# Skipping the unused places of an expert list, and a scatter that is waited for elsewhere

### What is the reference?

```
logits = x @ w_gate                                  # 8 experts
local_gate = sigmoid(x @ w_local)
e = argmax(logits[s]) if s == 0 or local_gate[s] < 0.5 else the expert of token s - 1
h = relu(x[s] @ w1[e])                               # 512 -> 1024
out[s] = softmax(logits[s])[e] * (h @ w2[e])         # 1024 -> 512
```

### Which lines change?

Three edits, all in `experts`. First, `places` reads IN_USE of each place ahead of anything else and puts the whole body under a branch on it, on every engine. Second, POOL's `stored` is gone: POOL no longer waits for its scatter, and DVE waits for the scatter's own semaphore `stored` ahead of `index`. So that the first tile has a count to wait for, POOL begins the block with a DMA of one number (4 bytes, from `consts` to a place in `x_heads`, which nobody reads any more). Third, SP waits for the last scatter at the end of its program, where POOL did before.

```
-def experts(nc, ctx, sorted_dram, counts, consts, w1, w2, out, stage, first_loaded):
+def experts(nc, ctx, sorted_dram, counts, consts, w1, w2, out, stage, first_loaded, first_mark):
...
         with eng.Fori(0, E // 2) as j:
             for par in range(2):
-                body(j, par)
+                with eng.If(entry(eng, IN_USE, 2 * j + par) > 0):
+                    body(j, par)
...
             load_rows(total, 0)
             sp.wait_ge(s["rows_loaded"], 16 * total + 16)
+            sp.wait_ge(s["stored"], 16 * total + 16)
             sp.sem_inc(s["weights_go"], 1)
...
-            pool.sem_inc(s["result_free"], 1)
+            pool.dma_start(first_mark, consts[0:1, 0:1]).then_inc(s["stored"], 16)
...
-                def stored(g):
-
-                    pool.wait_ge(s["stored"], 16 * g + 16)
-                    pool.sem_inc(s["result_free"], 1)
-
                 with pool.If(n > 0):
                     maybe_low2(0)
                     store(before)
                     maybe_low2(1)
-                    stored(before)
...
                 with pool.If(n > 1):
                     with pool.Fori(1, n) as i:
                         store(before + i)
-                        stored(before + i)
...
-                    dve.wait_ge(s["result_free"], g + 1)
+                    dve.wait_ge(s["stored"], 16 * g + 16)
...
-                    stage, first_loaded)
+                    stage, first_loaded, x_dram[0, 0:1, 0:1])
```

More of the change, by code:

```diff
@@ L1419, in experts @@
     names = ("w1_loaded1 w1_hi w1_lo w2_hi w2_lo rows_loaded x_turned xt_hi xt_lo tag_taken "
-             "first_done relu_a relu_b h_turned ht_hi ht_lo second_done result_ready stored result_free "
+             "first_done relu_a relu_b h_turned ht_hi ht_lo second_done result_ready stored "
              "pool_go weights_go")
```

### What did one profiled run look like?

One profiled execution on the slowest core, in us unless ns is written; L12 is line 12 of the kernel. 1 busy time (PEld: TensorE's weight loads), 2 busy tenths in 40 slices (PEclk: granted clock), 3 DMA queues, 4 the chain that ended last, 5 costly groups with the idle time before them and its releaser, 6 DMA issues. The chain is left out here.

```text
span 1274.0 us, 23890 instructions
## 1 busy us (share of the span) xinstructions
PE 1168.8 (92%) x7459; PEld 1051.3 (83%) x7460; DVE 785.7 (62%) x1501; ACT 567.0 (45%) x1022; POOL 535.4 (42%) x596
## 2 busy tenths in 40 slices
PE   6999999999999999997889999999718999799994
PEld 5999999999999999996778979888616788578783
DVE  4888888988888888896532634436235523443431
ACT  4666666666666666662412223222014411432320
POOL 6777777777777777753100010100013510440400
PEclk9999999999999999998899999999858999899997
DMA  5121221212111121102301020110057421531110
GB/s 188 44 65 56 65 65 47 65 56 65 39 63 62 59 65 61 31 9 75 95 1 38 1 75 0 55 64 6 32 162 264 172 83 40 207 107 37 34 41 21
DMA packets 49546, 86.39 MB, mean 68 GB/s; under 512 B 8110, under 2 KB 20526, under 8 KB 49520
## 3 DMA queue, kind: packets, MB, share of 16 engines
q1 hardware_dynamic: 39264, 52.49, 13.2%
q0 software_dynamic: 5952, 19.95, 4.6%
q10 hardware_dynamic: 4304, 13.64, 2.9%
HBM read 69.77 MB, written 17.33 MB: 68 GB/s over the span
## 5 line engine op out<-in xcount | busy, mean ns | idle before, releaser
L618 DVE TENSOR_SCALAR_CACHE_REDUCE probs<-scores 128x1152 f32<-128x1152 f32 x144 | 195.5, 1357 | 62.1 <-PE scores L472 61.1
L472 PE MATMUL scores<-k_t,q_t 128*128 128x384 f32 x960 | 202.0, 347 | 1.4 <-DVE probs L618 1.3
L570 ACT ACTIVATE probs<-probs,neg_max 128x1152 f32<-128x1152 f32 x144 | 181.8, 1262 | 0.0
L594 ACT CAST pt_h<-ring 128x384 fp32r<-128x384 f32 x288 | 138.9, 482 | 73.7 <-PE ring L479 67.9
L495 PE MATMUL acc<-pt_h,v_parts 128*128 128x256 f32 (+1 forms) x576 | 169.4, 316 | 0.6 <-DVE pt_l L684 0.6
L479 PE MATMUL ring<-consts,probs 128*128 128x128 f32 x1296 | 165.3, 273 | 0.7 <-DVE pt_l L684 0.7
L472 PEld LDWEIGHTS scores<-k_t,q_t 128*128 128x128 f32 x960 | 161.0, 189 | 2.2 <-DVE probs L618 2.1
L495 PE MATMUL acc<-pt_l,v_parts 128*128 128x256 f32 (+1 forms) x576 | 157.2, 295 | 0.0
L328 POOL TENSOR_TENSOR pt_l<-mid,pt_h 128x384 fp32r<-128x384 f32 x144 | 145.4, 1010 | 12.0
L479 PEld LDWEIGHTS ring<-consts,probs 128*128 128x128 f32 x1296 | 146.3, 141 | 2.4 <-DVE pt_l L684 1.8
L684 DVE TENSOR_TENSOR pt_l<-ring,pt_h 128x384 fp32r<-128x384 f32 x288 | 145.8, 548 | 0.0
(11 more groups left out here) (194 smaller groups left out, 2523.7 us busy)
## 6 DMA issues: line engine op xcount, KB each, us to landing
w_raw<-moe_w POOLq DMA_DIRECT2D x10, 1024.0 KB, 6.8
k_nat<-k SPq DMA_DIRECT2D x32, 288.0 KB, 2.8
v_nat<-v SPq DMA_DIRECT2D x32, 288.0 KB, 2.8
q_nat<-q SPq DMA_DIRECT2D x32, 256.0 KB, 2.9
w_raw<-moe_w ACTq DMA_DIRECT2D x3, 2048.0 KB, 10.2
rows_in<-sorted_tokens SPq DMA_DIRECT2D x23, 257.0 KB, 2.7
x_in<-x_heads SPq DMA_DIRECT2D x18, 256.0 KB, 3.3
x_heads<-x_pair SPq DMA_DIRECT2D x16, 256.0 KB, 2.3
```

Source lines behind the costliest of these rows:

```text
L472: mm = nc.tensor.matmul(scores[:, c, 0:CK], q_t[par][:, side, t * P:(t + 1) * P], k_t[par][:, c * CK:(c + 1) * CK], start=(i == 0), stop=( ...
L570: nc.scalar.activation(probs[n % 3][:], probs[n % 3][:], ACT.Exp, bias=neg_max[:, n % 3:n % 3 + 1], scale=-1.0, accum_out=row_sum[:, n:n + ...
L594: nc.scalar.copy(pt_h[:, 3 * c:3 * c + 3, n * P:(n + 1) * P], ring[c][:, 0:CK].rearrange("p (i r) -> p i r", i=3)).then_inc(s["high_done"], 1)
L618: nc.vector.tensor_scalar(probs[n % 3][:], scores[:, :, 0:CK], -0.5 * DH ** -0.5, None, ALU.mult, ALU.min, accum_out=neg_max[:, n % 3:n % ...
```

### What were the times without the change?

| | us |
|---|---|
| median of 3 runs | 1278.07 |
| lowest and highest | 1275.68, 1281.27 |
| span of the profiled execution | 1274.0 |
| the experts' block in it, from its barrier on | 948.8 to 1274.0 |
| busy in the span: PE, DVE, ACT, POOL | 1168.8, 785.7, 567.0, 535.4 |
| mean granted TensorE clock | 0.957 of full speed |

### Faster or slower?

| | before | after |
|---|---|---|
| median, us | 1277.88 (7 runs, 1273.22 to 1281.27) | 1269.73 (7 runs, 1268.53 to 1271.33) |
| span of the profiled execution, us | 1274.0 | 1269.1 |
| experts' block, from its barrier to the end, us | 325.2 | 317.6 |

The account below looks back on a forecast made before the run. Bound by PE's matmul chain between places, POOL's table reads and drain at the end, a w1 wait in the middle, and the start. -9.4 + 0.4 - 0.15 + 0.85 + 0.45 = -7.85, from 1278.07 to 1270.2 us; range 1266.0 to 1275.5.

Parts of the forecast that it names:

- The end: Program end: POOL skips its wait and most table entries, so its drain starts sooner; -9.4 us, bounds 9.0 to 10.4.
- the lower bound of 9.0: Program end: the gain in us if POOL's drain can't begin before the last scatter has landed.
- Place 2: Start of place 2: PE's extra entry, with a tenth of cover at most, makes it pause; +0.85 us.
- Place 4: Start of place 4: PE, otherwise running without a gap, pauses for its extra entry; +0.85 us, bounds 0 and 0.85.
- place 5: Start of place 5: PE's extra entry, partly covered by its sequencer's lead; +0.45 us, bounds 0 and 0.45.
- Place 3: Middle, PE's wait for w1: POOL on time starts the train 1.0 us sooner; with place 2's 0.85, -0.15.
- Place 1: Start of place 1: PE's extra entry hides under its wait for the next rows; 0, bounds 0 and 0.45.
- The start: Block start: SP's extra entry and branch delay the first rows' request by 0.75 us; +0.4, bounds 0 and 0.75.
- the starts eat it: Rival: place-start delays at upper bounds, no gain from POOL, smaller gain at the end; 1272.4 us, chance 0.16.
- the skips stall: Rival: POOL's two skips at the end each wait for instructions, 5.2 us more; 1275.4 us, chance 0.06.
- the end doesn't count: Rival: measured time doesn't follow POOL's last instructions, so only the losses are left; 1279.6 us, chance 0.05.
- this rival's price: Clock rival: new PE pauses at five place starts lower the clock, about 2.7 us each; 1286.0 us, chance 0.03.

Follow-up runs that it names:

- The branches alone: Kernel before with only the IN_USE branch added on every engine, POOL's waits kept; 1274.47 against 1277.51 us, ratio 0.9978.
- the waits alone: Changed kernel without any IN_USE branch, waits moved from POOL to DVE and SP; 1275.05 us, ratio 0.9973 against the kernel before.
- one branch for each round: Changed kernel with one IN_USE branch per round of two places, on POOL and DVE only; 1268.64 against 1278.21 us, ratio 0.9914.

### Why the prediction held

The time came out at 1269.7 for 1270.2. That the two lie within half a us is partly luck: two things are missing from the sum, and they stand behind this list. By its own steps:

- **The end, -9.4 (9.0 to 10.4).** Measured -9.5 in all five profiles that have both edits and POOL's branch at every place. The branches alone give 6.65 and the moved wait 2.61. The drain was the longer one, as taken: 2.76 us in all seven profiles with the waits moved, 2.68 in the four with POOL's waits. It is 2.76 with the waits alone too, where the scatter had landed 6.4 us before the drain began (1265.5, 1271.9), so those 0.08 us don't come from the scatter under way. It doesn't wait for the landing: in the run with one branch for each round it began at 1262.6, 1.3 us ahead of the landing, and the span ended at 1265.6, where landing and a whole drain behind it would have made 1266.6. That rules out the lower bound of 9.0. An empty place cost 0.9 us (two entries 0.9 apart; 0.83 by the run with one branch for each round), forecast 0.85.
- **Place 2, +0.85.** 0.78, shown by leaving PE's branch out (0) and by doubling it (1.55).
- **Place 4, +0.85, and place 5, +0.45.** 0.73 and 0.30. The cover of an odd place is 0.48; I had 0.45. The entry's price was taken too high, 0.85 for 0.78. And 0.45 as the loss was a slip: an entry of 0.85 less a cover of 0.45 leaves 0.40.
- **Place 3, -1.0.** Measured -1.0 in every run with the waits moved, and by the way that was forecast: POOL on time, a shorter tag copy. Together with place 2 the forecast was -0.15, and counted from result 8 w1's low parts are done after 19.07 us instead of 19.30, so -0.23. The branches alone leave that at 19.25. ACT's extra entry, costed at nothing, does have an effect where POOL waits (0.6 us sooner, alone), but POOL's own entry takes it back.
- **Place 1, absorbed.** Where PE waits for the next rows, as it did in the two profiles from which the change is read (0.55 us, and 0.80 with the change), the interval into place 1 is 13.3 to 14.3 us and shows nothing of the branch. In two profiles it didn't wait for them: 12.51 us in the second one before and 12.80 in the second one of the changed kernel, 0.3 more, as in place 5. So it is absorbed in some executions and costs 0.3 in others.
- **The start, +0.4 (0 to 0.75).** SP's request comes 0.74 us later. The first tag copy begins 9.37, 9.60, 9.22, 9.30 and 9.23 us behind the barrier in the five profiles with SP's branch, and 9.26, 9.05, 8.99, 9.01, 8.62 and 8.47 in the six without. The means are 9.34 and 8.90, so the term is about 0.4, but executions of the same start differ by as much: neither 0.1 nor 0.75 is ruled out. In the chain of the changed kernel the rows' transfer is shorter than in the earlier trace rows by most of what it starts later:

```profile
954.93 5.92 DMA rows_in<-sorted_tokens
...
963.34 10.99 DMA w_raw<-moe_w
```

By what the forecast drew from the Trainium skill, "DMA: Bandwidth & Descriptors", in the part on arbitration, it would have been the full 0.75. This pair of profiles shows 0.1 and the means 0.4; the scatter leaves it open. The w1 load behind it took 11.0 us, 9.7 before, and I first read that as a cost of the change: three tiles took 58.8 us and not 56.7. The other runs refute it. The profiles scatter from 55.8 to 59.2, the longest one without any branch, and their means are 57.4 us with SP's branch (five profiles) and 57.1 without (six).

Two things are not in the forecast's sum. The first is place 0. PE reads its entries there only when it has turned the first rows, so that its first matmul comes later by a whole entry. This is its row before and then after:

```profile
960.62 0.79 PE L1553 MATMUL first_ps<-w_h,xt_h 128*128 128x512 f32 x1 [1.40 <-DVE xt_l L1677]
```

```profile
964.24 0.79 PE L1548 MATMUL first_ps<-w_h,xt_h 128*128 128x512 f32 x1 [2.23 <-DVE xt_l L1672]
```

The wait is put down to DVE, but it is 1.40 us in all seven profiles without PE's branch, 2.23 in three with it, and 3.00 with two. From the turning of the rows to that matmul it takes 2.5 us without the branch, 3.35 with it and 4.1 with two. Whether the 0.83 us are paid in the end isn't shown: the chain of the changed kernel passes by them through the load of w1, and the first three tiles scatter by 3.4 us. The second is POOL's wait in place 1, told under "The branches alone": moving it brought nothing against the first profile before and 0.6 us against the second.

With the measured terms the sum is -9.5 + 0.78 - 1.0 + 0.73 + 0.30 + 0.4 = -8.3 us, beside 8.2 by the medians and 7.6 to 8.8 by the blocks of two profiles (325.2 less 317.6 and 316.4).

Nor is it in that sum how the clock comes back. Behind the long wait of place 3 the granted clock stays low for some us before it is full again. Stretches of the changed kernel, then of the one with the branch on POOL and DVE (busy time of PE, PEld, DVE, ACT, POOL, then the granted clock, DMA share and GB/s):

```profile
1100.00:1106.00 6.00, 0.00 (x0) 0.00 (x0) 5.82 (x4) 1.92 (x3) 5.22 (x3) 0.73 0.15 44
1106.00:1109.00 3.00, 2.62 (x6) 2.15 (x7) 0.00 (x0) 0.00 (x0) 2.67 (x3) 0.50 0.56 132
1109.00:1112.00 3.00, 3.00 (x15) 2.30 (x14) 0.00 (x0) 0.60 (x1) 3.00 (x2) 0.91 1.02 378
```

```profile
1105.00:1108.00 3.00, 3.00 (x9) 2.32 (x8) 0.00 (x0) 0.00 (x0) 3.00 (x2) 0.50 0.99 377
1108.00:1111.00 3.00, 3.00 (x14) 2.42 (x13) 0.10 (x1) 1.32 (x3) 1.99 (x2) 0.81 1.03 416
```

At 0.50 the array runs at the lower of its two levels, 1.2 GHz. In 3 us it gets through 9 matmuls where at 0.91 it gets through 15. Over all profiles the clock came back 9.1 to 12.8 us behind result 9, and the time from place 3's first matmul to its first result was 14.9 to 16.3 us, with and without the change (15.0 and 15.8 in two profiles of the changed kernel). It moves single profiles by up to 1.4 us. Both profiles of the kernel before are at the long end of place 3, so a share of that may belong to the longer pause; nine experiments don't settle it.

**The rivals.** That the starts eat it (1272.4) is out by the measured terms: places 2, 4 and 5 lose 1.8 us and the start about 0.4, where that rival needed 3.35 in all, and the 1.0 us of place 3 are there, which it left out. That the skips stall is out: the entries of the two empty places lie 0.9 us apart and the drain 0.9 behind the second. The Trainium skill, "Runtime: NRT & Kernel Launch", section "Instruction fetch mechanics", has a taken branch wait for a fetch if its target lies outside the part fetched already. No skip in these runs shows such a wait (0.05 us on POOL, 0.21 on PE); whether a target lay outside, they don't tell. That the end doesn't count is out: 9.5 us less there are 8.2 less in the median. And the clock didn't fall for the new pauses of up to 0.8 us: the tiles behind them take the same 12.50 us as before. (The working that the forecast shows for this rival's price doesn't come out: 6.0 less 3.74 is 2.3 us and not 2.7, and with that five pauses make 1283.7, which is under 0.5%.)

### What carries over to other kernels?

Look at the sequencer's register loads behind the last useful instruction: an engine can hold the end of a block for 10 us while its busy time shows nothing. A branch that skips work costs its own register load at every place where it is not taken, so put it on the engine that is late (here GpSimd), leave it off the one that has no lead (TensorE), and test as rarely as the data allows. Don't put it behind a wait that the engine is already late from: with GpSimd's waits kept, the branches gave 3.0 us, not 5.4. And compare two profiles from the barrier of the block that was changed, in several executions: here 2.7 us of the spans' difference lay in blocks that nobody had touched.

### What did the runs show of the hardware?

- GpSimd's sequencer waits neither for an indirect DMA to begin nor for it to end. Its next register instruction stood at 1259.2, ahead of the scatter at 1259.4, and with nothing to wait for, its next register load stands 0.3 to 0.4 us behind the scatter's start (1264.4 behind 1264.0) although that takes 0.98 us.
- GpSimd's drain at the end of the experts' block is 2.76 us long in the kernels with the waits moved, whether the last scatter is under way (1.3 us to go) or landed 6.4 us before, and 2.68 in those with GpSimd's waits. So the transfer doesn't set its length. What does wasn't tried. The barrier of the block ahead had 1.69.
- One entry of the table with its branch cost 0.78 us on TensorE, 0.83 to 0.9 on GpSimd past an empty place. TensorE's sequencer had 0 to 0.1 us of lead at the start of an even place (0.78 us lost behind a place of seven tiles, 0.73 behind one of five) and 0.48 in an odd one.
- After a pause of 7 to 8 us the granted clock came back 9.1 to 12.8 us behind the same result, in executions of nearly the same program. After one pause of 2.2 us it lay at 0.50 for some 3 us, and after one of 1.9 us it stayed at 1.00.
